# A bucketed attention kernel: own semaphore for two constants, one cast on another engine, and the copies of a hot part ahead of the scale's read-back

**Profile.** One profiled execution on the slowest core, in us unless ns is written; L12 is line 12 of the kernel. 1 busy time (PEld: TensorE's weight loads), 2 busy tenths in 40 slices (PEclk: granted clock), 3 DMA queues, 4 the chain that ended last, 5 costly groups with the idle time before them and its releaser, 6 DMA issues.

```text
span 795.6 us, 11859 instructions
## 1 busy us (share of the span) xinstructions
PE 773.9 (97%) x3840; PEld 647.5 (81%) x3840; DVE 554.8 (70%) x895; ACT 476.3 (60%) x921; POOL 127.3 (16%) x112
## 2 busy tenths in 40 slices
PE   5989999999999999999999999999999999999998
PEld 3879899899988777787888888888888888888886
DVE  4869999999997999999888988966442322223222
ACT  3869889889888687877666766755432222222221
POOL 5334524533539200000000000000000000000000
PEclk9999999999999999999999999999999999999999
DMA  5766767677474430000000132320000100001001
GB/s 114 156 159 151 169 152 180 154 168 181 114 182 113 129 124 0 1 2 1 0 1 15 26 102 84 106 81 13 0 1 1 53 1 1 0 1 54 0 1 54
DMA packets 64603, 56.54 MB, mean 71 GB/s; under 512 B 31664, under 2 KB 50352, under 8 KB 64560
## 3 DMA queue, kind: packets, MB, share of 16 engines
q1 hardware_dynamic: 62848, 55.52, 27.5%
q10 hardware_dynamic: 1712, 0.46, 0.3%
HBM read 29.57 MB, written 3.19 MB: 41 GB/s over the span
## 4 chain that ended last, share of the span: by engine, by line
PE 73%; DVE 16%; DMA 3%; issue 3%; POOL 1%; SPq 1%; ACT 1%; DVEq 0%; ACTq 0%; POOLq 0%
PE acc L718 28%; PE h_ps L689 27%; PE slot L232 5%; PE turn_ps L353 5%; PE pv_ps L313 3%; PE pv_ps L315 3%; DVE sqr L824 2%; DVE row_min L501 2%; DVE pol L845 2%; DVE pt_lo L548 2%; DVE pol L837 1%; DMA kA<-k_hot 1%; DVE pol L856 1%; DVE pol L831 1%; DVE wout_lo L885 1%
## 5 line engine op out<-in xcount | busy, mean ns | idle before, releaser
L689 PE MATMUL h_ps<-x_hi,win_lo 128*128 128x512 f32 x384 | 151.6, 395 | 0.0
L689 PE MATMUL h_ps<-x_lo,win_hi 128*128 128x512 f32 x384 | 151.4, 394 | 0.0
L689 PE MATMUL h_ps<-x_hi,win_hi 128*128 128x512 f32 x384 | 151.2, 394 | 0.0
L739 ACT ACTIVATE g_hi<-pol 128x512 fp32r<-128x512 f32 x96 | 60.9, 634 | 129.5 <-PE acc L718 105.3
L869 DVE TENSOR_TENSOR g_lo<-pol,g_hi 128x512 fp32r<-128x512 f32 x96 | 65.9, 686 | 101.4 <-ACT g_hi L739 101.2
L548 DVE TENSOR_TENSOR pt_lo<-turn_ps,pt_hi 128x384 fp32r<-128x384 f32 x192 | 98.0, 551 | 12.1 <-ACT pt_hi L452 10.7
L452 ACT ACTIVATE pt_hi<-turn_ps 128x384 fp32r<-128x384 f32 x192 | 84.2, 490 | 22.9 <-PE turn_ps L353 21.8
L501 DVE TENSOR_REDUCE row_min<-slot 128x1 f32<-128x768 f32 x96 | 90.6, 944 | 6.6 <-PE slot L232 6.6
L428 ACT ACTIVATE E<-slot,row_min 128x768 f32<-128x768 f32 x96 | 87.4, 910 | 2.7 <-DVE row_min L501 2.7
L689 PEld LDWEIGHTS h_ps<-x_lo,win_hi 128*128 128x128 f32 x384 | 72.2, 188 | 16.9
L689 PEld LDWEIGHTS h_ps<-x_hi,win_hi 128*128 128x128 f32 x384 | 72.2, 188 | 16.8
(11 more groups left out here) (105 smaller groups left out, 1367.3 us busy)
## 6 DMA issues: line engine op xcount, KB each, us to landing
win_raw<-in_moe_w_in SPq DMA_DIRECT2D x32, 256.0 KB, 3.1
wout_raw<-in_moe_w_out SPq DMA_DIRECT2D x32, 256.0 KB, 2.8
q_nat<-in_q SPq DMA_DIRECT2D x16, 192.0 KB, 3.4
v_nat<-in_v SPq DMA_DIRECT2D x8, 384.0 KB, 4.6
scale<-softmax_scale SPq DMA_DIRECT2D x16, 192.0 KB, 3.1
qA<-q_hi SPq DMA_DIRECT2D x15, 192.0 KB, 2.5
qB<-q_hi SPq DMA_DIRECT2D x15, 192.0 KB, 3.0
qB<-q_lo SPq DMA_DIRECT2D x15, 192.0 KB, 3.2
```

The costliest lines, as they stand in the source:

```text
L689: mm = eng.matmul(h_ps[t % 4][:, :], w[:, ws], columns(x, kt, c), start=kt + n == 0, stop=kt == KT - 1 and n == 2)
L739: eng.activation(g_hi[:, t % TEMPS, :], pol[:, t % TEMPS, :], ACT.Copy).then_inc(mlp_sems["g_hi"], 1)
```

**Starting point.**

- Time, median of 3 runs: 796.71 us (795.78 to 798.22)
- The profiled execution: time, span: 797.45 us, 795.6 us
- PE busy: 773.9 us (97%)
- DVE, ACT, POOL busy: 554.8 (70%), 476.3 (60%), 127.3 us (16%)
- TensorE clock granted: 0.998 of full speed
- Chain that ended last, by engine: PE 73%; DVE 16%; DMA 3%; issue 3%
- `pats`, `counts` issued at: 4.77, 5.40 us
- `ca`, `cb` issued at: 9.79, 10.74 us
- k_hot of pair 1, second half, done by ScalarE: 39.24 + 0.59 = 39.83 us
- v of pair 1 issued at: 40.56 us

**Computes.**

```python
# attention, q, k, v: (2, 8, 768, 64) float32; proj: (64, 6)
q_bits = (q @ proj > 0); k_bits = (k @ proj > 0)
q_bucket = sum(q_bits * 2**i); k_bucket = sum(k_bits * 2**i)
scores = where(q_bucket == k_bucket, q @ k.T / 8, -1e9)
attn = exp(scores - max); attn = attn / (sum(attn) + 1e-9)
x = attn @ v                      # heads side by side: (1536, 512)
# layer 1, w_in (512, 2048), w_out (2048, 512)
h = x @ w_in
g = (a0 + a1*h + a2*h**2 + a3*h**3) / (1 + |b0|*|h| + |b1|*h**2 + 1e-6)
x = g @ w_out
# layer 2, the same shapes
h = x @ w_in2
x = (h - tanh(h)) @ w_out2
```

**Patch.**

- `pats` and `counts` keep the semaphore `consts`, which is now waited for at 32; `ca` and `cb` get a semaphore of their own, `coefs`, which ScalarE waits for before `cb_abs` (now after the first two exponentials) and VectorE before the last pair.
- In pair 0 the cast of k into `opA[0][1]` goes from VectorE to ScalarE, with its own count `t_hi_k`; the cast into `opB[0][1]` stays on VectorE and counts `t_hi_kb`.
- `spread_scale` is split into `scale_out` (write) and `scale_in` (wait for the write's landing, read-back). For head 0 of every pair the load of v and the two hot copies of the next pair now stand between the two.

```diff
@@ -73,10 +73,10 @@
     sems = {name: top.enter_context(nc.semaphore("s_" + name))
             for names in ADDED_BY.values() for name in names}
     loads = {name: top.enter_context(nc.semaphore("s_" + name))
-             for name in ["ident", "consts", "ready", "coef", "proj", "q", "k", "v", "out", "ops0", "ops1",
+             for name in ["ident", "consts", "coefs", "ready", "coef", "proj", "q", "k", "v", "out", "ops0", "ops1",
                           "scale_out0", "scale_out1", "scale_in0", "scale_in1", "pool_here", "sync_here"]
              + ["t_turn", "t_q", "t_k", "t_dots", "t_bits", "t_hot", "t_hot_q", "t_hot_k",
-                "t_hi_q", "t_hi_k", "t_lo"]
+                "t_hi_q", "t_hi_k", "t_hi_kb", "t_lo"]
              + [f"w_in{j}" for j in range(J)] + [f"w_out{j}" for j in range(J)]}
     mlp_sems = {name: top.enter_context(nc.semaphore("m_" + name)) for name in
                 ["h", "g2", "acc", "square", "ln", "r0", "tanh", "g_hi", "w_in_hi", "w_out_hi",
@@ -285,14 +285,15 @@
                     mm = eng.matmul(slot[0][o:o + KB, 0, 0:HALF], proj_bd[:, x, :],
                                     turned[x][:, h * HALF:(h + 1) * HALF], start=True, stop=True)
             mm.then_inc(loads["t_dots"], 1)
-            eng.wait_ge(loads["consts"], 16 * N_CONST)
+            eng.wait_ge(loads["consts"], 32)
             eng.wait_ge(loads["t_bits"], 1)
             for h in range(2):
                 for x in range(2):
                     eng.matmul(first_bank[x][h][:, 0:HALF], pats[:, 2 * x + h, :], bits[:, :],
                                start=True, stop=True).then_inc(loads["t_hot"], 1)
             eng.wait_ge(loads["t_hi_q"], 2)
-            eng.wait_ge(loads["t_hi_k"], 2)
+            eng.wait_ge(loads["t_hi_k"], 1)
+            eng.wait_ge(loads["t_hi_kb"], 1)
             eng.wait_ge(loads["t_lo"], 2)
             eng.wait_ge(loads["t_hot_q"], 2)
             eng.wait_ge(loads["t_hot_k"], 2)
@@ -394,7 +395,10 @@
                            ).then_inc(loads["t_hi_q"], 1)
             eng.activation(opB[0][0][D:2 * D, :], turned[0][0:D, :], ACT.Copy
                            ).then_inc(loads["t_hi_q"], 1)
-            eng.wait_ge(loads["consts"], 16 * N_CONST)
+            eng.wait_ge(loads["t_k"], 2)
+            eng.activation(opA[0][1][0:D, :], turned[1][0:D, :], ACT.Copy
+                           ).then_inc(loads["t_hi_k"], 1)
+            eng.wait_ge(loads["consts"], 32)
             for e in range(2):
                 o = D - e * D
                 for h in range(2):
@@ -402,9 +406,10 @@
                     eng.activation(opA[e][1][o:o + D, hs[h]], first_bank[1][h][o:o + D, 0:HALF],
                                    ACT.Relu, bias=counts[o:o + D, 1:2]
                                    ).then_inc(loads["t_hot_k"], 1)
-            eng.activation(cb_abs[:, :], cb[:, :], ACT.Abs).then_inc(loads["coef"], 1)
             for m in range(AHEAD - 1):
                 act_exp(eng, 0, m)
+            eng.wait_ge(loads["coefs"], 32)
+            eng.activation(cb_abs[:, :], cb[:, :], ACT.Abs).then_inc(loads["coef"], 1)
         def staged_free(eng, b):
@@ -480,12 +485,11 @@
                 eng.tensor_copy(turned[1][:, hs[h]], first_bank[1][h][:, 0:HALF]
                                 ).then_inc(loads["t_k"], 1)
             eng.wait_ge(loads["t_k"], 2)
-            eng.tensor_copy(opA[0][1][0:D, :], turned[1][0:D, :]).then_inc(loads["t_hi_k"], 1)
-            eng.tensor_copy(opB[0][1][0:D, :], turned[1][0:D, :]).then_inc(loads["t_hi_k"], 1)
+            eng.tensor_copy(opB[0][1][0:D, :], turned[1][0:D, :]).then_inc(loads["t_hi_kb"], 1)
             eng.wait_ge(loads["t_dots"], 1)
             eng.tensor_scalar(bits[:, :], slot[0][:, 0, 0:HALF], 0.0, None, ALU.is_gt
                               ).then_inc(loads["t_bits"], 1)
-            eng.wait_ge(loads["consts"], 16 * N_CONST)
+            eng.wait_ge(loads["consts"], 32)
             for e in range(2):
                 o = D - e * D
                 for h in range(2):
@@ -935,8 +939,6 @@
             if t % J == SKEW - 1 and t >= L + J:
                 dve_y(eng, (t - L) // J - 1)
-        N_CONST = 4
-
         with nc.Block() as block:
             @block.sync
@@ -997,8 +999,9 @@
                     eng.dma_start(opA[e][1][other, :].bitcast(F32), st_hot[1][other, :].bitcast(F32)
                                   ).then_inc(loads[f"ops{e}"], 16)
-                def spread_scale(p, e):
-
+
+
+                def scale_out(p, e):
                     eng.wait_ge(sems["recip"], BIAS + 2 * p + e + 1)
                     here()
                     if not is_zero(p):
@@ -1006,6 +1009,8 @@
                         here()
                     eng.dma_start(scale_d[e].rearrange("(r t) -> r t", t=T), row_inv[:, e, :]
                                   ).then_inc(loads[f"scale_out{e}"], 16)
+
+                def scale_in(p, e):
                     eng.wait_ge(loads[f"scale_out{e}"], 16 * (p + 1))
                     here()
                     eng.wait_ge(sems["xn"], BIAS + p)
@@ -1033,12 +1038,14 @@
                         load_qk(p + 2, 0)
                         load_qk(p + 2, 1)
                     copy_split(p + 1, 0)
-                    spread_scale(p, 0)
+                    scale_out(p, 0)
                     load_v(p + 1)
                     copy_hot(p + 1, 0)
+                    scale_in(p, 0)
                     copy_split(p + 1, 1)
                     copy_hot(p + 1, 1)
-                    spread_scale(p, 1)
+                    scale_out(p, 1)
+                    scale_in(p, 1)
                 for e in range(2):
                     eng.dma_start(nat[0][:, :, e, :], q_d[0, :, e]).then_inc(loads["q"], 16)
@@ -1052,8 +1059,8 @@
                 load_v(0)
                 load_qk(1, 0)
                 load_qk(1, 1)
-                eng.dma_start(ca[:, :], coef_a).then_inc(loads["consts"], 16)
-                eng.dma_start(cb[:, :], coef_b).then_inc(loads["consts"], 16)
+                eng.dma_start(ca[:, :], coef_a).then_inc(loads["coefs"], 16)
+                eng.dma_start(cb[:, :], coef_b).then_inc(loads["coefs"], 16)
                 eng.sem_inc(loads["ops0"], 128)
                 eng.sem_inc(loads["ops1"], 32)
@@ -1066,7 +1073,8 @@
                     load_weight(0, "in", j)
                 for j in range(EARLY_OUT):
                     load_weight(0, "out", j)
-                spread_scale(PAIRS - 1, 0)
+                scale_out(PAIRS - 1, 0)
+                scale_in(PAIRS - 1, 0)
                 for x in range(2):
                     eng.wait_ge(loads[f"ops{x}"], 128 * PAIRS)
                 eng.wait_ge(sems["aux"], aux_hot(PAIRS - 1, 1, 1))
@@ -1078,7 +1086,8 @@
                     eng.wait_ge(sems[f"scores{m}"], BIAS + T * PAIRS)
                 for kind, j in LATE[FREE_FIRST:FREE_SCORES]:
                     load_weight(0, kind, j)
-                spread_scale(PAIRS - 1, 1)
+                scale_out(PAIRS - 1, 1)
+                scale_in(PAIRS - 1, 1)
                 eng.wait_ge(sems["pv"], BIAS + GROUPS * PAIRS)
                 eng.wait_ge(sems["xlo"], BIAS + PAIRS)
                 for kind, j in LATE[FREE_SCORES:]:
@@ -1134,7 +1143,8 @@
                 with eng.Fori(1, PAIRS - 2) as p:
                     dve_att(eng, p)
                 dve_att(eng, PAIRS - 2, turn=False)
-                eng.wait_ge(loads["coef"], 1)
+                eng.wait_ge(loads["coef"], 2)
+                eng.wait_ge(loads["coefs"], 32)
                 eng.wait_ge(loads["ready"], 2)
                 dve_att(eng, PAIRS - 1, prepare=False, turn=False, last=True)
                 for t in range(2, NT + 1):
```

**Outcome.** New time over old: 0.9943, so faster.

| | before | after |
|---|---|---|
| Time, median of 8 runs each, same chip | 797.43 us (795.78 to 798.22) | 793.84 us (789.96 to 794.70) |
| Ratio, 95% interval | | 0.9943 (0.9924 to 0.9963) |
| Profiled execution: time, span | 797.45, 795.6 us | 794.70, 792.9 us |
| PE busy | 773.9 us | 771.3 us |

The kernel became faster by 0.57%, 3.6 us. Its own executions fell into two groups: 789.96, 790.82 and 791.15 us, and five from 793.73 to 794.70.

The account below looks back on a forecast made before the run. Attention was taken as paced by TensorE except where it waits; three waits gave 1.9 (start) + 1.9 (passage to pair 1) + 0.8 (pair 7) = 4.6 us, from 796.7 to 792.1 us, range 790.3 to 794.3.

Parts of the forecast that it names:

- The start: Pair 0's hot matmuls, no longer waiting for `cb`, begin at 11.4 instead of 13.25 us: a gain of 1.9 us.
- GpSimd's staging would move by only 0.5 us: Passage from pair 0 to pair 1: GpSimd's staging chain moves only 0.5 us, so about 0.7 us of wait may stay.
- The 3.8 us that I forecast for the start and the passage together: Two terms of the sum: 1.9 us from the start plus 1.9 us from the passage to pair 1.
- The cast on ScalarE: Pair 0's kA cast leaves VectorE (1.56 us) and fits ScalarE's idle time; the bits themselves hardly move.
- VectorE's remaining cast: Start of pair 0: the kB cast, now first to meet GpSimd's subtraction, should stretch in the kA cast's place.
- The passage to pair 1: The 2.58 us wait of pair 1's scores for k_hot shrinks by 1.9 us; about 0.7 us may stay.
- bound by k_hot's own readiness, about 37.9: Passage to pair 1: k_hot leaves once ready, about 37.9 us instead of being issued at 41.69, about 3.8 sooner.
- the 2.7 that I had put down for the passage and pair 7: Two terms of the sum: 1.9 us from the passage to pair 1 plus 0.8 us from pair 7.
- Pair 7: Its 0.78 us wait for k_hot goes, as k_hot could be issued 2.6 us or more sooner: gain 0.8 us.
- The worst case, a read-back that delays every passage: Scale's read-back behind k_hot delays operand copies 0.5 us in seven passages, start's gain lost: about 800 us; slower 0.02.
- the range: Forecast time of the whole kernel, 790.3 to 794.3 us around 792.1; faster by over 0.3% given 0.88.

**Why the forecast time held and its sum did not.**

The forecast was 792.1 us, 4.6 us less than before, and the measured median 793.84, 3.6 less than the 797.43 of before beside it. The main cause of the gain is that the hot copy of k (k_hot) for pair 1 leaves earlier, because SyncE no longer waits for the write of the scale to land before issuing it: the reordering alone took the kernel from 798.03 to 791.47 us, and the two changes of the start alone left it at 798.01 (before: 798.01). In a second session the same change took 791.35 us, 6.8 less than before. Point by point:

- **The start, forecast to give 1.9 us.** The mechanism was right (the hot matmuls began at 11.40 instead of 13.25 us, the first scores at 13.37 instead of 15.57), but not its worth. This is the step that failed: I added it to the sum as if pair 0's computation set the passage to pair 1, although I had noted that GpSimd's staging would move by only 0.5 us. The chain of the changed kernel shows that it does not. From the landing of the operand copies for pair 0's second head at 25.87 us it runs over GpSimd's staging and ten DMAs that SyncE issues in order, and reaches the scores of pair 1 at 45.09 without TensorE. Whatever pair 0 gains ends in the wait. With the semaphore alone the scores of pair 1 started at 47.15 instead of 47.79 and the time stayed at 798.20. The 3.8 us that I forecast for the start and the passage together did come at the first score tile of pair 1, but from the order of the DMAs: 3.60 us with the reordering and the start of before, 2.70 and 3.81 in two executions of the whole change.
- **The cast on ScalarE, forecast to move the bits hardly at all.** It brought them from 11.09 to 10.71 us, and with the cast back on VectorE the kernel took no longer that shows (791.74 us against 793.84 and 791.35 for the change). VectorE's remaining cast stretched to 1.42 us beside GpSimd's subtraction, as forecast.
- **The passage to pair 1, forecast to give 1.9 us with a wait of 0.7 left.** The step "bound by k_hot's own readiness, about 37.9" was wrong in its cause and by 0.8 us in its size: k_hot was ready at 35.54 and issued at 38.69, because SyncE was still issuing the copies ahead of it, v among them. The wait was 4.18 us in one profiled execution and 1.24 in another. And a term was missing: TensorE's clock. Behind waits of 2.58 us (before), 3.38, 3.79 and 4.18 us it fell to 0.50 for some tiles, behind 0.85 or 1.24 us it did not; one execution with both changes of the start and the old order kept it behind a wait of 3.63 us, so the length alone does not decide it. This is why the reordering alone gives 6.6 us and not the 2.7 that I had put down for the passage and pair 7. Its trace has 3.6 us from the earlier hot copy, 1.6 from the fall of the clock that it spares, 0.3 at pair 4 and 1.0 at pair 7. With a long wait filled with transposes that nobody reads, nothing else changed, the kernel took 791.19 us instead of 792.41. The Trainium skill, TensorE: Matmul & The Clock Gate, section "HAM oscillation — how this bites in real kernels", tells of a matmul kernel whose DMA waits drop the clock so that the work behind them starts cold; the trace of the changed kernel agrees (0.50 from 45 to 50 us behind the idle 4 us), the one with the wait of 3.63 us shows no such fall.
- **Pair 7, forecast to give 0.8 us.** Right: between the score tiles ahead of and at pair 7 the lead grew from 1.95 to 2.98 us, and by the same 1.03 us with the reordering alone. A delay at pair 4 that I had not listed gave 0.3 more.
- **The worst case, a read-back that delays every passage,** did not come: from pair 1's third tile (54.80 and 53.22 us) to pair 3's last the lead of the changed kernel moved by less than 0.1 us.

That the time fell into the range is luck: two errors cancelled, a start that gives nothing by itself, and a fall of the clock that the new order can spare. They cancel differently from one execution to the next; the times go from 789.96 to 794.70 us. Two executions have a trace. In one the clock rises before 18 us, pair 0 runs 4.3 us ahead of the kernel before, waits 4.18 us and pays for it at the lower clock (794.70). In the other it rises past 20 us, pair 0 is 1.8 us slower, waits 1.24 us and pays nothing (790.78). With the reordering and the old start even an early rise does no such harm: in its trace the clock had risen by 19.17 us and the wait was 0.85. All its six executions lay from 791.08 to 791.87 us; of the 14 of the change, in other sessions, five were below 791.08 and seven above 791.87. So the changes of the start did not shorten this kernel on the whole and made its time uneven. What decides when the clock rises stays open, and so do the 0.9 us by which k_hot landed later in the slower execution.

The sum for the execution of 794.70 us, in its lead over that of the kernel before: 2.20 (start) + 2.10 (clock earlier, up to pair 0's last tile) - 1.60 (longer wait) - 1.12 (lower clock behind it) + 0.29 (up to pair 4) + 1.11 (up to pair 7) - 0.20 (after it) = 2.78 us at the last score tile, against 2.75 measured at the end.

A version that beats both kernels keeps the new start and puts v behind the hot copies: 789.28 us, 8.7 below before (798.01), with a spread of 1.2 us. There the start is probably worth something, since the wait it used to run into is 0.30 us: with the hot copies ahead of the write of the scale and of v, old and new start took 790.95 and 789.48 us, on two chips. With that order and the extra transposes at the start the time was 788.91 us, the lowest of all.

Not tried: issuing the hot copies from another engine's queue, and a shorter staging on GpSimd, which the chain names next.

**What to carry to other kernels.**

Before counting a gain ahead of a wait, follow the chain that releases the wait: if it runs over a DMA issuer's program and another engine's staging, only what shortens that chain counts, and the rest turns into a longer wait. On an issuer that works in order, put the small copy that someone waits for ahead of the large load that nobody needs yet, and ahead of any wait for a landing. Price a TensorE wait with the tiles behind it too: where the clock falls behind it, the wait costs more than its length.

**What the runs showed of the hardware.**

- The issuer's waits are paid by all its later DMAs. In the kernel before, k_hot was ready at 39.83 and left at 41.69, since SyncE stood at the landing of the scale's write until 39.75 and then had the read-back, v and q_hot to issue first. The Trainium skill, DMA: Bandwidth & Descriptors, section "Anatomy of one DMA — SWDGE (gpsimd) path", says that a semaphore wait happens on the issuing sequencer before dispatch; the trace agrees for DMAs that SyncE issues: none left between 35.95 and 39.90 us.
- The landing of the same copy (192 KB by the profile's list of DMAs) took 6.27 and 5.36 us when it was issued behind a load of 384 KB, and 2.95 us when it was issued ahead of it. Other copies are in flight at the same time, and no run takes the two apart from them.
- An engine's duration can name its clock where the clock's column doesn't. In the kernel before, the column reads 1.00 from 12 to 24 us, yet two score products there take 0.98 us, as they do at 0.50 in the changed kernel (45.09), and 0.59 at the higher level. The time of the rise also differed between executions of the same program: between 16 and 18 us in one profile of the changed kernel, between 20 and 22 in the other, where the first products at 13.43 us (0.58) had still been at the higher level.
- In the kernel before, VectorE's cast of 64 x 768 took 1.56 us from 9.03, while GpSimd subtracted (8.36 to 10.17), and 0.54 for the next one, begun at 10.51 between two of GpSimd's subtractions; on ScalarE the same cast beside GpSimd's took 0.84 (changed kernel). No run takes the subtraction away to show that it is the cause.
